# Expert-layer start of a fused attention and mixture-of-experts kernel: second group's rows ahead of three weight pieces, dense weight loads from the seventh step

## The edit

It has two parts. SyncE issues `load_rows(1)`, with the waits for `s_xs0` and `s_zero` ahead of it, between pieces 4 and 5 and no longer behind piece 7. And the dense blocks are loaded and split nine steps later: ScalarE issues blocks 0 and 1 at step 6 (the seventh), after a wait for the second group's rows (`s_xl[1]`), block j is split at step 9 + 3j, and block j + 2 is loaded at step 10 + 3j. The last block is split at step 60.

```diff
         ROWS_FIRST = 4
+        DENSE_FROM = 9
...
                     if w == ROWS_FIRST:
                         for i in range(TG + 1):
                             sp.wait_ge(s_xf[i], 16)
+                    if w == ROWS_FIRST + 1:
+                        sp.wait_ge(s_xs0, 32)
+                        sp.wait_ge(s_zero, 16)
+                        load_rows(1)
                     if t > 0 and w % FC == FC // 2 and t + 1 < NG:
                         load_rows(t + 1)
                     load_weights(w, e)
-                if t == 0:
-                    sp.wait_ge(s_xs0, 32)
-                    sp.wait_ge(s_zero, 16)
-                    load_rows(1)
...
-                    if w % 3 == 0 and w // 3 < DP:
-                        dense_low(w // 3)
+                    at = w - DENSE_FROM
+                    if at >= 0 and at % 3 == 0 and at // 3 < DP:
+                        dense_low(at // 3)
...
-                    if w % 3 == 0 and w // 3 < DP:
-                        dense_high(w // 3)
-                    if w % 3 == 1 and w // 3 + 2 < DP:
-                        act_e.wait_ge(s_ws, w // 3 + 1)
-                        dense_load(w // 3 + 2)
+                    at = w - DENSE_FROM
+                    if at == -3:
+                        act_e.wait_ge(s_xl[1], 32)
+                        for j in range(2):
+                            dense_load(j)
+                    if at >= 0 and at % 3 == 0 and at // 3 < DP:
+                        dense_high(at // 3)
+                    if at >= 0 and at % 3 == 1 and at // 3 + 2 < DP:
+                        act_e.wait_ge(s_ws, at // 3 + 1)
+                        dense_load(at // 3 + 2)
...
-            for j in range(2):
-                dense_load(j)
             for t in range(NG - 1):
                 group(t)
```

## The program it belongs to

```
attn: for t in range(768):                       # per batch (4), head (8), width 48
    S_re, S_im = a[t] * (S_re, S_im)             # complex decay
    S_re += outer(k[t], v[t]);  y[t] = q[t] @ S_re
x = y reshaped to (3072 tokens, 384)
moe (8 experts): logits = x @ w_gate + modality_bias[modality_id]
    e = argmax(logits);  g = softmax(logits)[e]
    x = g * (relu(x @ w1[e]) @ w2[e])            # w1: 384x1024, w2: 1024x384
dense: out = (silu(x @ w_gate) * (x @ w_val)) @ w_out   # 384 -> 1536 -> 384
```

## Baseline

| What | us |
|---|---|
| median of 3 runs | 992.68 (992.22 to 993.64) |
| the profiled execution, its own time | 994.66 |
| span of its trace | 992.9 |
| TensorE busy in the span | 924.4 (93%) |
| VectorE busy | 559.9 (56%) |
| ScalarE busy | 375.7 (38%) |
| GpSimd busy | 184.4 (19%) |

### Its profile

The page is one execution under the profiler, slowest core; times in us unless marked ns, Lnnn a source line. Parts: engine busy times, 40 slices in busy tenths (PEclk is TensorE's granted clock), DMA queues, the critical chain, the costliest instruction groups (busy, mean ns, idle before and its releaser), DMA issues.

```text
span 992.9 us, 15493 instructions
## 1 busy us (share of the span) xinstructions
PE 924.4 (93%) x5986; PEld 882.4 (89%) x5986; DVE 559.9 (56%) x960; ACT 375.7 (38%) x538; POOL 184.4 (19%) x207
## 2 busy tenths in 40 slices
PE   2589999999958999999999999999999999999996
PEld 0467978888847999999998999999999999999995
DVE  5998787746554665666644444454454444545442
ACT  7998897846343444544431010101101010011101
POOL 5335253532851311100000010000101010010101
PEclk9799999999958999999999999999999999999998
DMA  9996964330368877766421010000001010000000
GB/s 174 129 185 93 131 115 66 41 58 1 129 215 288 282 254 237 228 199 212 138 70 52 1 48 1 27 23 24 25 1 48 1 40 9 25 24 1 24 2 24
DMA packets 201782, 90.57 MB, mean 91 GB/s; under 512 B 150479, under 2 KB 196831, under 8 KB 201700
## 3 DMA queue, kind: packets, MB, share of 16 engines
q1 hardware_dynamic: 188772, 62.92, 28.6%
q0 software_dynamic: 4288, 14.18, 4.1%
q10 hardware_dynamic: 8640, 12.39, 3.7%
HBM read 69.72 MB, written 19.72 MB: 90 GB/s over the span
## 4 chain that ended last, share of the span: by engine, by line
PE 84%; ACT 4%; DMA 3%; issue 3%; DVE 3%; SPq 2%; POOL 1%; POOLq 0%; ACTq 0%; DVEq 0%
PE psum L2083 30%; PE psum L2095 15%; PE psum L2034 10%; PE psum L2047 10%; PE psum L1786 4%; PE psum L1795 4%; PE psum L1776 2%; PE psum L1831 2%; PE psum L1812 2%; PE psum L1834 2%; PE psum L1765 1%; PE psum L1767 1%; ACT L1386 1%; PE psum L2004 1%; DMA group_work<-x_scratch,sorted_id 1%
## 5 line engine op out<-in xcount | busy, mean ns | idle before, releaser
L2083 PE MATMUL psum<-xT_parts,w_parts 128*128 128x384 f32 x1728 | 318.5, 337 | 1.6 <-issue 1.6
L2083 PEld LDWEIGHTS psum<-xT_parts,w_parts 128*128 128x128 f32 x1728 | 303.9, 188 | 1.9 <-issue 1.9
L1368 DVE TENSOR_TENSOR group_work<-group_work,psum 128x384 f32<-128x384 f32 x96 | 53.3, 555 | 235.0 <-ACT group_work L1743 234.9
L1743 ACT ACTIVATE group_work<-psum 128x384 f32<-128x384 f32 x96 | 47.2, 491 | 364.3 <-PE psum L2083 359.6
L2095 PE MATMUL psum<-w_parts,act_parts 128*128 128x384 f32 x864 | 168.0, 338 | 1.7 <-DVE act_parts L1375 1.7
L2095 PEld LDWEIGHTS psum<-w_parts,act_parts 128*128 128x128 f32 x864 | 152.4, 188 | 4.4 <-DVE act_parts L1375 4.4
L638 POOL DMA_INDIRECT out<-group_work,sorted_id x24 | 23.4, 977 | 535.2 <-ACT group_work L1750 530.4
L2034 PE MATMUL psum<-xT_parts,expert_parts 128*128 128x400 f32 x576 | 120.1, 354 | 0.0
L2047 PE MATMUL psum<-act_parts,expert_parts 128*128 128x400 f32 x576 | 115.8, 346 | 0.0
L2034 PEld LDWEIGHTS psum<-xT_parts,expert_parts 128*128 128x128 f32 x576 | 106.5, 193 | 0.2
L2047 PEld LDWEIGHTS psum<-act_parts,expert_parts 128*128 128x128 f32 x576 | 105.9, 190 | 0.2
(11 more groups left out here) (201 smaller groups left out, 1054.4 us busy)
## 6 DMA issues: line engine op xcount, KB each, us to landing
group_work<-in_w SPq DMA_DIRECT2D x128, 192.0 KB, 3.4
yT_scratch<-group_work ACTq DMA_DIRECT2D x8, 600.0 KB, 6.0
arena<-in_q SPq DMA_DIRECT2D x24, 192.0 KB, 4.2
arena<-in_k SPq DMA_DIRECT2D x24, 192.0 KB, 4.1
arena<-in_v SPq DMA_DIRECT2D x24, 192.0 KB, 4.1
x_scratch<-x_all SPq DMA_DIRECT2D x24, 192.0 KB, 1.9
group_work<-yT_scratch SPq DMA_DIRECT2D x8, 576.0 KB, 3.8
xs_scratch<-group_work POOLq DMA_DIRECT2D x7, 576.0 KB, 4.8
```

The lines of the kernel that those rows point to most:

```text
L1368: link(nc.vector.tensor_tensor(sig[:, w % 2, :], sig[:, w % 2, :], psum[:, w % 2, 0:GW], ALU.mult))
L2083: last = nc.tensor.matmul(psum[:, b, 0:GW], wt[:, i, k, f * P:(f + 1) * P], x_p[:, j, g % 2, k, 0:GW], start=(k == n == 0), stop=(k == KC ...
```

## On the chip

Faster: a run takes 0.59% less time than it did.

The changed kernel takes 986.99 us in the median (986.32 to 987.63, 4 runs), the kernel before 992.9 beside it (4 runs): a ratio of 0.9941, with a 95% interval of 0.9926 to 0.9955. The profiled execution took 987.05 us, its span 985.3.

What follows compares the result with a forecast made beforehand. TensorE, busy 93%, was held by one stall on the second group's rows at the expert layer's start. Median 992.68 less 3.2 (up(5) sooner) less 1.25 (clock) gave 988.2 us, range 985.0 to 991.3.

Steps and rivals of the forecast that it cites:

- The place of the gain: Expert layer's start: TensorE's single stall of 4.73 us before the second group's transpose, plus 2.5 us for the dropped clock.
- given back later: Rival, chance 0.10: dense blocks' later start delays a transfer or the dense layer; one collision of 2.0 us gives 990.2.
- Gather: Gather of three tiles, issued at 294.65: 3.4 us to landing instead of 7.37, within 2.3 to 7.37.
- Store: Store of the gathered tiles, ahead of the rows load: median 4.8 us, between 4.0 and 5.5, landing at 303.14.
- Rows load's issue: SyncE sees the store 0.81 us later and issues the second group's rows load 0.58 us after, at 304.53.
- rival of the removed bytes: Chance 0.20: all 2.36 MB removed come off the chain at 389 GB/s, 6.1 us; up(5) at 311.3, total 986.8.
- The check on the Trainium skill: Gather term: all engines' transfers share 16 DMA engines, so removed bytes count alike, whoever issued them.
- Piece 5: New wait before up(5): issued at 305.6 behind the rows load, 5.1 us to landing, then split; up(5) at 312.7.
- that sign: Wrong in the weights if up(5) starts over 9 us after the rows load's issue.
- The clock: up(5) and down(4): about 2.0 us idle keeps 2.4 GHz, saving 2.5 us; half, 1.25, was counted.

Runs made afterwards that it cites:

- The kernel kept busy: The kernel before, with 22 extra matmuls of 400 columns ahead of the second group's first transpose, result not used: 990.2 us, ratio 0.9981.
- the first part alone: Against the kernel before, only the rows load moved ahead of pieces 5 to 7, dense blocks left where they were: 994.2 us, ratio 1.0015.

## Review

### Why the prediction was right, and where its steps were off

- **The place of the gain** was right: the single stall before xtr(1, 0), its two prices (idle time and clock), and nearly nothing given back later (0.4 us).
- **Gather.** Taken as 3.4 us, measured 3.56 (3.29 and 3.36 in the other two traces of the changed kernel). 3.4 was called the longest of the first gathers, but the very first of the four, issued at 285.41 and not among those of the earlier trace rows, took 4.3. The choice fell well; the reason given for it was too strong.
- **Store.** Taken as the median, 4.8 us; measured 3.41, below even the 4.0 given as the lower bound in the earlier trace rows. All of those seven stores had weight loads issued during them or shortly before, and this one had none for 5 us before it nor while it ran. It is the term furthest off, by 1.4 us. In the changed kernel the median of the same line rose to 5.8 us: its second store, issued at 309.57, runs in the burst shown above.
- **Rows load's issue.** On the scale of before it went out at 302.7 (G plus 8.06). The forecast said 303.95, its rival of the removed bytes 302.55. Over the kernels it fits the rival: with three blocks or pieces (384 KB each) fewer in flight the rows load came 2.0 and 2.7 us sooner, with five 4.8 to 5.2, with six 5.9 to 6.2, against 1.0 us each by the earlier trace rows. The two halves together save more than the sum of each alone (5.9 against 4.6; why was not tested). The check on the Trainium skill, DMA: Bandwidth & Descriptors, "Issuing engines are not separate DMA queues", agrees as far as one trace each can tell: bytes of ScalarE's loads counted like those of SyncE's, a little more if anything (2.7 to 2.0 us for the same 1.18 MB).
- **Piece 5** was rightly named as the new wait. Its load was taken as 5.1 us and took 5.69 (6.58 and 5.30 in the other two traces). So up(5) stood 9.3 us behind the rows load's issue, and the prediction had said that over 9 us would show it wrong in the weights: that sign did appear, narrowly (10.2 and 8.9 in the other two). up(5) was forecast for 312.7 and came at 312.0 on the scale of before. That it came so near is in part luck: its issue was 1.2 us sooner than forecast, its load 0.6 longer.
- **The clock** is the term that moved the sum most. I took half of 2.5 us, because no row told whether the timed runs had the drop. The kernel kept busy shows they did, by 0.5 to 3.3 us, and its trace gives 2.4. With the whole term the forecast would have been 987.0; that this is the measured number is luck too, since up(5) came 0.7 us sooner and 0.4 us were lost behind up(6). The 1.98 us between the profiled execution and the median need not be a missing drop; the variation of the work ahead of the expert layer, 1.7 us between the two traces, is nearly enough for it, though that was not tested. As for the idle time, the prediction had rows at 1.55 and 3.2 us and took its own 2.0 us to lie on the near side. It did: the changed kernel kept the clock behind 1.17, 1.21 and 2.03 us, but the run with 18 extra matmuls lost it behind 2.34. The forecast was nearer to losing this term than its words say.
- **Forecast and first rival.** The chain behaved as the rival of the removed bytes (chance 0.20) said, and by its number, 986.8, that rival lies nearer to the result than the forecast (0.48). up(5) itself came midway between the two: 312.0, with 311.3 by the rival and 312.7 by the forecast.
- **What the prediction did not ask** is which half does it. It summed both halves into one chain, and there the question was hidden. The dense blocks' late start alone gives 0.995; the rows moved ahead alone give 1.0015. Moved together, the rows' part brings the rows load 3.3 us further forward and sets piece 5 behind it, which costs as much. The forecast treated this wait as a small remainder; for this half it is the whole account.

What stays open: why the first part alone should lose 0.15% (the interval nearly reaches no change; up(5) is 0.7 us later after G, but up(6) is not).

### What to carry to other kernels

When a wait ends a chain of transfers, ask first whose bytes travel beside it, and take away those that nothing needs yet, here the dense layer's weights, used 200 us later. Moving a transfer ahead of others in a queue only helps if what it overtakes can spare the time: price the overtaken ones as the next wait. And forecast each half of a change by itself as well as the whole, since halves that share one stall don't add.

### What the runs showed that I had not expected

- A store of 576 KB landed in 3.41 us with no weight load issued beside it, and in 7.2 us at most in the same kernel (the source of the store, the changed kernel):

```profile
DMA to landing us min/median/max: 3.4/5.8/7.2
```

- Filling an idle time with matmuls whose results nobody uses was worth about 0.2% of this kernel (0.05% to 0.33%), though the rows load was issued no sooner.
- A matmul of plain float32 with 128 columns counts twice in the trace and took 0.37 us of TensorE's time at mostly 1.2 GHz (6.68 us for 18).
